# Attention, dense layer and routed experts on one core: start, turns of the identity, last tile, and k before q

**Profiler page.** One profiled execution on the slowest core, in us unless ns is written; L12 is line 12 of the kernel. 1 busy time (PEld: TensorE's weight loads), 2 busy tenths in 40 slices (PEclk: granted clock), 3 DMA queues, 4 the chain that ended last, 5 costly groups with the idle time before them and its releaser, 6 DMA issues.

```text
span 1153.7 us, 17965 instructions
## 1 busy us (share of the span) xinstructions
PE 1129.1 (98%) x5648; PEld 959.1 (83%) x5649; DVE 637.7 (55%) x970; ACT 622.4 (54%) x1020; POOL 431.6 (37%) x361
## 2 busy tenths in 40 slices
PE   7999999999999999999999999999899999999997
PEld 6666666666699999999999999999799988898996
DVE  6788888888455536554564534334514286133550
ACT  5888888888544443553345434444135375243461
POOL 6444555454345423435344522223103036103321
PEclk9999999999999999999999999999899999999999
DMA  3243222223333332234233344531536189116611
GB/s 74 64 128 88 60 60 56 53 57 91 94 110 110 110 113 93 97 109 158 82 109 102 112 161 166 181 119 49 194 142 246 55 316 362 68 55 265 254 41 55
DMA packets 118698, 140.17 MB, mean 121 GB/s; under 512 B 30739, under 2 KB 90643, under 8 KB 118656
## 3 DMA queue, kind: packets, MB, share of 16 engines
q1 hardware_dynamic: 113264, 120.81, 31.7%
q0 software_dynamic: 2800, 11.71, 2.7%
q10 hardware_dynamic: 2592, 7.12, 2.0%
HBM read 124.74 MB, written 16.17 MB: 122 GB/s over the span
## 4 chain that ended last, share of the span: by engine, by line
PE 88%; ACT 4%; DVE 3%; issue 2%; DMA 1%; ACTq 1%; SPq 0%; POOL 0%; DVEq 0%; POOLq 0%
PE banks L1308 13%; PE banks L1480 9%; PE banks L1412 7%; PE banks L1416 7%; PE banks L1419 7%; PE banks L1353 7%; PE banks L1354 7%; PE banks L1355 7%; PE banks L1293 3%; PE banks L1294 3%; PE banks L1270 3%; PE banks L1464 3%; PE banks L1466 3%; PE banks L1465 3%; ACT w_hi L812 2%
## 5 line engine op out<-in xcount | busy, mean ns | idle before, releaser
L574 POOL TENSOR_TENSOR wout_lo<-w_raw,wout_hi 128x768 fp32r<-128x768 f32 x64 | 119.3, 1864 | 270.4 <-ACT wout_hi L754 264.2
L1308 PE MATMUL banks<-prob,v_ones 112*128 112x448 f32 x384 | 167.9, 541 | 0.7 <-ACT even_raw L701 0.7
L999 DVE TENSOR_TENSOR g_raw<-g_raw 128x448 f32<-128x448 f32 x64 | 53.4, 835 | 166.0 <-ACT g_raw L764 165.9
L1412 PE MATMUL banks<-g_hi,wout_lo 128*128 128x448 f32 x384 | 144.2, 375 | 0.0
L1353 PE MATMUL banks<-xhi,win_lo 128*128 128x448 f32 (+1 forms) x384 | 141.2, 368 | 1.1 <-DVE logits L1042 1.1
L1419 PE MATMUL banks<-g_hi,wout_hi 128*128 128x448 f32 x384 | 142.0, 370 | 0.0
L1416 PE MATMUL banks<-g_lo,wout_hi 128*128 128x448 f32 x384 | 142.0, 370 | 0.0
L1354 PE MATMUL banks<-xlo,win_hi 128*128 128x448 f32 (+1 forms) x384 | 140.5, 366 | 0.0
L1355 PE MATMUL banks<-xhi,win_hi 128*128 128x448 f32 (+1 forms) x384 | 140.5, 366 | 0.0
L533 POOL TENSOR_TENSOR rrms<-ssq,neg_half 112x8 f32<-112x8 f32 x48 | 78.6, 1638 | 123.0 <-DVE ssq L933 123.0
L949 DVE TENSOR_REDUCE maxima<-banks 112x2 f32<-112x896 f32 x96 | 103.7, 1080 | 2.3 <-PE banks L1270 0.8
(11 more groups left out here) (175 smaller groups left out, 2400.3 us busy)
## 6 DMA issues: line engine op xcount, KB each, us to landing
w_raw<-in_moe_w_in_dram SPq DMA_DIRECT2D x64, 384.0 KB, 4.0
w_raw<-in_moe_w_out_dram SPq DMA_DIRECT2D x64, 384.0 KB, 4.5
w_raw<-in_moe_w_dram SPq DMA_DIRECT2D x64, 384.0 KB, 7.6
w_raw<-in_moe_w_dram SPq DMA_DIRECT2D x48, 512.0 KB, 5.8
xrow<-sorted_rows ACTq DMA_DIRECT2D x18, 386.0 KB, 3.3
qk_raw<-in_q_dram SPq DMA_DIRECT2D x48, 112.0 KB, 2.4
qk_raw<-in_k_dram SPq DMA_DIRECT2D x48, 112.0 KB, 2.3
v_ones<-in_v_dram SPq DMA_DIRECT2D x48, 112.0 KB, 2.6
```

The costliest lines, as they stand in the source:

```text
L574: pool.tensor_tensor(wout_lo[c % 2][:], w_raw[c % RAW][:, 1], wout_hi[c % 2][:].bitcast(F32), ALU.subtract).then_inc(w_out_low, 1)
L1308: mm = pe.matmul(weigh, v_ones[r][:, t], prob[m % 3][:, t], start=(t == 0), stop=(t == TB - 1))
L1412: pe.matmul(acc, wout_lo[r][:, cols], g_hi[r][:], start=(c == 0), stop=False)
```

**Old kernel.**

| quantity | value |
|---|---|
| time, median of 3 (lowest, highest) | 1154.77 us (1153.33, 1155.95) |
| the profiled execution: its time, its span | 1155.37 us, 1153.7 us |
| busy share: PE, PEld, DVE, ACT, POOL | 98%, 83%, 55%, 54%, 37% |
| share of the chain that ended last: PE, ACT, DVE | 88%, 4%, 3% |
| mean granted TensorE clock | 0.994 |
| granted clock, us 814 to 820, 826 to 832, 832 to 838, 838 to 844 | 1.00, 0.71, 0.73, 1.00 |
| PE busy, us 26 to 40 | 13.33 of 14.00 us |
| weight loads of the warm-up ahead of the turn of head 0 | 1.76 to 9.13 us |
| qk_n of head 0 written by POOL | 7.68 to 8.72 us |
| the last transposes of router rows (12 loads, from us 808.24) | 2.56 us |

**Reference program.**

```python
# q, k, v: (4, 12, 448, 64) f32
q_n, k_n = rmsnorm(q, g_q), rmsnorm(k, g_k)
attn = softmax(q_n @ k_n.T / sqrt(64))          # per head
x = (attn @ v) laid out as 1792 tokens x 768
x = relu(x @ w_in)**2 @ w_out                   # 768 -> 2048 -> 768
e_idx = argmax(x @ w_gate); gate_w = softmax(x @ w_gate)[e_idx]
eom = sigmoid(x @ w_output_gate)
for e in range(8):                              # one expert per token
    out[e_idx == e] = gate_w * eom * (relu(x @ w1[e]) @ w2[e])
```

**Patch.** Five places change. The first k is loaded through ScalarE's queue instead of SyncE's. Four of six constant fills go from POOL to DVE. In each head k is evicted, copied and split before q, and the waits that meant "both halves of the bank are read" now name q's low part. The turns of the identity ahead of the first expert tile become 112 instead of 96, write another bank, and 14 more follow the turn of the tile's rows. The last tile's two output halves are scaled by ACT and DVE, one each, instead of both by ACT.

```diff
...
                 own, _ = half(r)
                 sp.dma_start(v_ones[r][:, :, own], v_rows[ds(i, 1)].rearrange("a p t d -> (a p) t d")).then_inc(v_loaded[r], 16)
 
-            load_qk(0, 0)
+
+            sp.dma_start(qk_raw[0][:, 0], q_rows[0]).then_inc(qk_loaded[0], 16)
             load_qk(0, 1)
             with nc.allow_non_contiguous_dma("gains, once"):
                 for c, g in enumerate((g_q, g_k)):
...
                 pool.memset(v_ones[r][:, :, half(r)[1]], 1.0).then_inc(ones_set, 1)
             pool.memset(ones_c[:], 1.0).then_inc(tri_set, 1)
             pool.wait_ge(ident_set, 3)
-            for r in range(3):
-                pool.memset(q_ml[r][:].bitcast(F32), 0.0).then_inc(const_set, 1)
-                pool.memset(k_oh[r][:].bitcast(F32), 1.0).then_inc(const_set, 1)
+            pool.memset(q_ml[0][:].bitcast(F32), 0.0).then_inc(const_set, 1)
+            pool.memset(k_oh[0][:].bitcast(F32), 1.0).then_inc(const_set, 1)
 
             def inverse_rms(u, m):
                 i, r = 6 * u + m, m % 2
...
 
         @block.scalar
         def _(act):
+            act.dma_start(qk_raw[0][:, 1], k_rows[0]).then_inc(qk_loaded[0], 16)
+
             def square(u, m):
                 i, r = 6 * u + m, m % 3
                 act.wait_ge(qk_loaded[r], 32 * (2 * u + m // 3 + 1))
...
 
             def high_q(u, m):
                 i, r = 6 * u + m, m % 3
-                act.wait_ge(turned, i + 1)
                 if isinstance(u, int) and m == 0:
                     act.wait_ge(gains_set, 2)
                 act.mul(q_hh[r][0:D], turn[0:D], gain[0:D, 0:1]).then_inc(q_high, 1)
 
             def high_k(u, m):
-                r = m % 3
+                i, r = 6 * u + m, m % 3
+                act.wait_ge(turned, i + 1)
                 if isinstance(u, int) and m == 0:
                     act.wait_ge(const_set, 6)
                 act.copy(k_oh[r][D:P], turn[D:P]).then_inc(k_high, 1)
...
                 if there(u, m):
                     exp_half(u, m, 1)
                 if there(u, m + 3):
+                    high_k(u, m + 3)
                     high_q(u, m + 3)
-                    high_k(u, m + 3)
+                    copy_k(u, m + 3)
                     high_q_again(u, m + 3)
-                    copy_k(u, m + 3)
                 if there(u, m + 5) and not filling(u, m):
                     square(u, m + 5)
                 n, phase = finishing(u, m)
...
                     high_w2(e, c)
                 with act.Fori(first, end) as n:
                     tile(n)
-            scale_sums(all_tiles(act))
+            n = all_tiles(act)
+            act.wait_ge(tile_done, n + 1)
+            act.wait_ge(y_stored, 16 * n + 16)
+            act.activation(y[:, 0:HALF], banks[:, SUM, 0:HALF], ACT.Copy, scale=scales[:, ds(n, 1)]).then_inc(y_set, 1)
 
         @block.vector
         def _(dve):
+            for r in (1, 2):
+                dve.memset(q_ml[r][:].bitcast(F32), 0.0).then_inc(const_set, 1)
+                dve.memset(k_oh[r][:].bitcast(F32), 1.0).then_inc(const_set, 1)
             dve.memset(empty_row[:], 0.0).then_inc(fill_set, 1)
             dve.wait_ge(fill_set, 1)
             dve.memset(empty_row[:, DM + 1:DM + 2].bitcast(I32), FAR).then_inc(fill_set, 1)
...
                 if there(u, m + 2):
                     max_half(u, m + 2, 0)
                 if there(u, m + 3):
+                    low_k(u, m + 3)
                     low_q(u, m + 3)
-                    low_k(u, m + 3)
                 if there(u, m + 2):
                     max_half(u, m + 2, 1)
                 if there(u, m + 5) and not filling(u, m):
...
                     low_w2(e, c)
                 with dve.Fori(first, end) as n:
                     tile(n)
-            set_numbers_of(all_tiles(dve))
+            n = all_tiles(dve)
+            set_numbers_of(n)
+            dve.wait_ge(tile_done, n + 1)
+            dve.tensor_scalar(y[:, HALF:DM], banks[:, SUM + 1, 0:HALF], scales[:, ds(n, 1)], None, ALU.mult).then_inc(y_set, 1)
 
         @block.tensor
         def _(pe):
...
                 i, r = 6 * u + m, m % 3
                 pe.wait_ge(normed, i + 1)
                 if behind(u, m, 1):
-                    pe.wait_ge(k_low, i)
+                    pe.wait_ge(q_low, i)
                 if behind(u, m, 2):
                     pe.wait_ge(shift_set, i - 1)
                 for t in range(TB):
...
                 i, r = 6 * u + m, m % 3
                 pe.wait_ge(row_max, 2 * i + 2)
                 if there(u, m + 1):
-                    pe.wait_ge(k_low, i + 2)
+                    pe.wait_ge(q_low, i + 2)
                 elif isinstance(u, int):
-                    pe.wait_ge(k_low, HEADS)
+                    pe.wait_ge(q_low, HEADS)
                 pe.transpose(turn[0:TB, 0:QP], maxima[r][:], ident[0:QP, 0:QP]).then_inc(max_turned, 1)
 
             def score_half(u, m, c):
...
                 return mm
 
 
-            with pe.Fori(0, 12) as _:
-                for _ in range(8):
-                    pe.transpose(banks[:, 7, 0:P], ident[:], ident[:])
+            def keep_busy(n):
+                for _ in range(n):
+                    pe.transpose(banks[:, SUM, 0:P], ident[:], ident[:])
+
+            with pe.Fori(0, 14) as _:
+                keep_busy(8)
             turn_rows(0)
+            keep_busy(14)
             pe.wait_ge(table_set, 4)
 
             def tile(e, n):
```

**Estimate beforehand.** TensorE was taken to bound most of the kernel, with gains at the seams: 2.5 (first expert tile's clock) + 0.8 (fill) + 0.5 (last tile) = 3.8 us, so 1151.0 us, between 1149.3 and 1153.7.

**Outcome.** New time over old: 0.9976, so close to no change.

| | time, median (lowest to highest), runs | ratio to before, 95% interval |
|---|---|---|
| before | 1155.59 us (1152.93 to 1158.06), 19 | 1 |
| after | 1152.16 us (1151.08 to 1156.07), 19 | 0.9976 [0.9970, 0.9983] |

The ratio is worth 2.8 us of 1155.6 (2.0 to 3.5); the two medians lie 3.4 us apart, within that interval. The profiled execution after took 1152.06 us, with a span of 1150.4 us and a mean granted clock of 0.995; the one before had a span 3.3 us longer.

The account below looks back on a forecast made before the run.

Parts of the forecast that it names:

- the clock in the first expert tile: Ahead of the first expert tile: added turns hold TensorE's clock at its upper level; 2.5 us with the few matmuls around.
- the fill of attention: Start of attention: first k leaves sooner, and DVE starts sooner with k first; together 0.8 us.
- the last tile: End of kernel: two halves taking 1.05 us on ACT, side by side about half; 0.5 us go.
- about 12 x 0.19 = 2.3 us go: First expert tile: twelve matmuls at 0.25 us each instead of 0.44, if the clock holds its upper level.
- about 0.6 us idle behind the 14 turns: Behind the rows' turn, first expert tile: 14 turns last 1.5 us of the 1.94 us wait for the split.
- k first, in the fill: Attention's fill: DVE, waiting 0.42 us for q's high part, starts about 0.13 us sooner in some three steps.
- the steady heads: Attention once filled: k before q moves ACT and DVE work inside slack, TensorE being busy; nothing counted.
- leaves 0.42 us sooner, which carries to head 0's evictions: Attention's fill: first k and the loads behind it leave 0.42 us sooner, carrying to head 0's evictions; part of 0.8 us.
- The path to a slower kernel: Ahead of first expert tile: 112 turns meet the lower clock, end some 6 us later; about 1156.5 us; slower 0.05.

**Why the prediction was right in sum, and where it was off.**

Forecast were 1151.0 us from a kernel of 1154.77, 3.8 us less, with 2.5 us from the clock in the first expert tile, 0.8 us from the fill of attention and 0.5 us from the last tile. Measured were 1152.16 against 1155.59 us, by the ratio of 0.9976 a gain of 2.8 us (2.0 to 3.5).

**The main cause was named rightly, its size was read from one execution.** The largest single part of the gain, about half of it, is TensorE's clock in the first expert tile, held at 2.4 GHz by the added turns of the identity (112 instead of 96 ahead of the turn of the tile's rows, and 14 behind it). With these turns as the only change the kernel gained 1.6 us (ratio 0.9986, 0.9977 to 0.9995), and its mean granted clock over the runs rose from 0.9931 to 0.9946. Over a span of about 1152 us that is 3.5 us less at the lower level (2 x 0.0015 x 1152), and a matmul there takes 0.44 us instead of 0.24: 1.6 us again (3.5 x (1 - 0.24/0.44)). This working takes the whole rise of the clock for the tile's; the profiles show dips in the router and the fill too, which the mean does not tell apart. Taken the other way, all the rest of the change without the turns gained 1.7 us of the 2.8, which leaves 1.1 us for them; the intervals allow both. The forecast of 2.5 us is the price of the dip in the one profile at hand, 6.8 us long. Executions of two other kernels with the old turns show a dip of 3.5 us (7.04 us from the split of the rows to the first h, the tile's first result) or none (5.40 us), beside the 8.13 us of that profile. The mean of the three is 1.4 us above the 5.44 us of the kernel after. The term that was mis-sized is "about 12 x 0.19 = 2.3 us go", twelve matmuls at the upper level instead of the lower: it is true of the long dip (8.13 against 5.44 us, 2.7 us), not of the mean execution, where the runs show 1.1 to 1.6 us. The forecast also left about 0.6 us idle behind the 14 turns; the wait of 1.94 us less their 1.53 us leaves 0.41 us, and 0.41 us was measured.

The Trainium skill, page "TensorE: Matmul & The Clock Gate", section "Part 1: The HAM clock gate", says that the gate's phase against the kernel varies from run to run, so that the same kernel shows a different number of slow matmuls at its start. The traces agree at the start, where the turn of head 0, held by the warm-up, begins between 8.56 and 10.04 us in eight profiles. At the tile, in mid-kernel, the low stretch varies too (0, 3.5 or 6.8 us in three kernels with the same code at this seam).

**That TensorE's idle time there is the handle** was right. With no turns at the seam at all the mean clock was 0.986 to 0.989 in every run, the clock was low when the rows landed, and the gain over the kernel before fell to 0.3 us (ratio 0.9997, 0.9988 to 1.0006). With 112 turns ahead but none behind the rows' turn, the clock fell again in the profiled execution, with an idle wait of 1.94 us for the split; the kernel's time (ratio 0.9980, 0.9971 to 0.9989) does not tell it from the whole change.

**k first, in the fill,** (k's half of a head evicted and split ahead of q's) was forecast at about 0.13 us in each of three steps, 0.4 us in all. The mechanism holds: three of the intervals from one reduction of maxima to the next shrink by 0.12, 0.11 and 0.10 us (2.27 to 2.15, 2.86 to 2.75, 2.81 to 2.71). Measured are 0.5 us in all: from the maxima ahead of the pipeline's first product with v to that product, 11.46 and 11.47 us with k first, 11.97 us without. Nothing is gained in the steady heads, as forecast: 122.4 us over the same twenty-odd heads in either order. TensorE is busy through them, 13.33 of 14.00 us from us 26 to 40 before the change. The kernel with k first as its only change gained 0.3 us, not told from nothing (ratio 0.9997, 0.9986 to 1.0008).

**The first k "leaves 0.42 us sooner, which carries to head 0's evictions"** was wrong as a mechanism. The k did leave at 0.88 instead of 1.35, 0.47 us sooner (0.42 is the length of its issue, not the distance), but head 0's square started at 3.81 instead of 3.54 (3.67 in another kernel with the new loads), for it now waited for q, and the warm-up holds head 0's turn until 9.1 us anyway. The two main profiles do differ by 0.40 us up to the second maxima (6.76 against 7.13 us from the turn of head 0, and the turn itself 0.03 earlier). But two kernels with the old loads need 6.72 and 6.73 us too, and one with the new loads took 7.18 us; the profile before had caught a late landing of head 2's k. Whether the earlier loads make such landings rarer was not tried.

**The last tile,** with its two output halves scaled by two engines side by side, gave 0.48 us where 0.5 was forecast: 1.53 us instead of 2.01 from the last group of matmuls to the step behind the scaling.

**The path to a slower kernel,** the 112 turns of the identity meeting the lower clock, happened in no profile: the block took 12.21 us in all four that have it. A milder form did: in one, the rows had landed 0.5 us before the block ended.

So the sum is 1.1 to 1.6 us for the clock in the tile, 0.5 for k first in the fill, 0.5 for the last tile, and up to 0.4 for the landing: 2.1 to 3.0 us, beside the measured 2.8. That the sum meets the measured gain is in part luck, as the forecast and this sum both leave out two places that the change does not edit. The router ahead of the seam took 10.43 us before and 12.05 us after (from the gate logits to the turns of the identity), with the clock low for 3.5 and 6.8 us. In eight profiles the long dip stands in all five kernels with k first, whose logits start 0.7 to 1.7 us sooner, and in none of the three with q first. If the sooner start brings the long dip, the router takes back up to 1.6 us of what the fill gives. The dense layer took 0.6 us less after (487.3 instead of 487.9 us), with TensorE at its upper clock in both; over eight profiles it took 486.6 to 487.3 us with k first and 487.6 to 487.9 with q first. Whether k first is the cause of either was not tried. How the gain divides more finely stays open: the intervals of the partial kernels reach about 1 us to either side.

**What to carry to other kernels.**

A dip of TensorE's clock that one profile shows at a seam is one draw; price it by several profiles, or by the mean granted clock of many runs, before it goes into a sum at full length. When TensorE is to be kept busy up to an event that comes from memory, look at both waits, the one for the data and the one behind its first use: with the first alone covered the clock fell again in the one profile taken, though the runs did not show a loss. Reordering work on engines beside a busy TensorE paid in the few steps of the fill and not in the steady heads, so count steps there, not heads. Time gained ahead of a place whose clock dips should be followed through that place before it is added up.

**What the runs showed of the hardware that was not expected.**

- With the old turns, idle waits of 1.33 and 1.94 us left the clock up in one execution; with waits of 1.22 and 1.94 us there were 3.5 us at the lower level in another, and with 2.32 and 1.94 us there were 6.8 us. Nearly the same idle time had different outcomes.
- From the start of the block of turns to the rows' landing 11.7 to 12.8 us pass (814.25 to 825.94, 813.95 to 826.72) in kernels that do the same there, so a block of turns of fixed length, 12.2 us, is too short or too long by about half a microsecond.
- With q and k of head 0 issued at the same time from two queues, the first square started at 3.67 to 3.81 us in five profiles; with both from one queue, 0.46 us apart, at 3.41 to 3.54 us in three.
- A dense stretch of some 490 us in which TensorE stays at its upper clock took 486.6 to 487.9 us in eight kernels that do the same there: the profiles differ by up to 1.3 us without a dip.
